# A new order of the set-up work on five engines, and kv in 24 transfers instead of 12

**Trace summary.** One profiled execution on the slowest core, in us unless ns is written; L12 is line 12 of the kernel. 1 busy time (PEld: TensorE's weight loads), 2 busy tenths in 40 slices (PEclk: granted clock), 3 DMA queues, 4 the chain that ended last, 5 costly groups with the idle time before them and its releaser, 6 DMA issues.

```text
span 1304.4 us, 19643 instructions
## 1 busy us (share of the span) xinstructions
PE 1284.8 (99%) x5642; PEld 1055.2 (81%) x5642; DVE 981.8 (75%) x1736; ACT 908.5 (70%) x1574; POOL 415.8 (32%) x323
## 2 busy tenths in 40 slices
PE   7899999999999999999999999999999999999998
PEld 5678888888888888888888888888888888888886
DVE  5886877867778778687786786877868777778765
ACT  3667777677777777677777766777767767776765
POOL 4945043152240431522405315134053151340400
PEclk8999999999999999999999999999999999999999
DMA  9000001000000000000100100000001000000000
GB/s 379 18 17 25 25 8 32 8 24 24 10 31 16 16 32 8 24 24 8 32 16 16 32 8 24 24 8 32 11 21 30 11 24 24 8 24 8 17 17 9
DMA packets 17935, 36.81 MB, mean 28 GB/s; under 512 B 3456, under 2 KB 3584, under 8 KB 17280
## 3 DMA queue, kind: packets, MB, share of 16 engines
q1 hardware_dynamic: 17632, 36.54, 8.4%
q10 hardware_dynamic: 288, 0.07, 0.0%
HBM read 30.22 MB, written 6.39 MB: 28 GB/s over the span
## 4 chain that ended last, share of the span: by engine, by line
PE 97%; DVE 1%; ACT 1%; DMA 1%; SPq 0%; POOL 0%; issue 0%
PE ps_y L811 14%; PE ps_y L815 14%; PE ps_y L812 14%; PE ps_h L815 13%; PE ps_h L811 13%; PE ps_h L812 13%; PE ps_x L811 2%; PE ps_x L815 2%; PE ps_x L812 2%; PE ps_s L811 2%; PE ps_s L815 2%; PE ps_s L812 2%; DMA q_raw<-qT 1%; PE ps_y L873 0%; DVE parts_max L639 0%; DVE g_lo L710 0%
## 5 line engine op out<-in xcount | busy, mean ns | idle before, releaser
L710 DVE SCALAR_TENSOR_TENSOR g_lo<-ps_h,g_hi 128x512 fp32r<-128x512 f32 x384 | 262.4, 689 | 191.1 <-ACT g_hi L516 185.9
L377 POOL TENSOR_TENSOR s_sb<-s_sb,max_sb 128x512 f32<-128x512 f32 x138 | 179.1, 1336 | 682.9 <-DMA max_sb<-max_row 682.9
L520 ACT ACTIVATE g_full<-ps_h 128x512 f32<-128x512 f32 x384 | 229.8, 599 | 189.4 <-PE ps_h L815 178.7
L516 ACT ACTIVATE g_hi<-ps_h 128x512 fp32r<-128x512 f32 x384 | 226.2, 596 | 151.9 <-PE ps_h L815 151.3
L815 PE MATMUL ps_y<-g_lo,down_hi 128*128 128x512 f32 x768 | 299.4, 390 | 2.7 <-DVE g_lo L710 2.7
L811 PE MATMUL ps_y<-g_hi,down_hi 128*128 128x512 f32 x768 | 299.3, 390 | 0.0
L812 PE MATMUL ps_y<-g_hi,down_lo 128*128 128x512 f32 x768 | 299.0, 389 | 0.0
L720 DVE TENSOR_TENSOR g_lo<-g_full,g_hi 128x512 fp32r<-128x512 f32 x384 | 263.0, 690 | 43.7 <-ACT g_hi L524 37.0
L815 PEld LDWEIGHTS ps_y<-g_lo,down_hi 128*128 128x128 f32 x768 | 144.3, 188 | 33.7 <-DVE g_lo L710 3.6
L389 POOL TENSOR_TENSOR exp_sum<-exp_sum,s_sb 128x512 f32<-128x512 f32 x92 | 140.2, 1524 | 90.4 <-ACT s_sb L497 89.5
L812 PEld LDWEIGHTS ps_y<-g_hi,down_lo 128*128 128x128 f32 x768 | 144.4, 188 | 30.1
(11 more groups left out here) (167 smaller groups left out, 1720.4 us busy)
## 6 DMA issues: line engine op xcount, KB each, us to landing
kv_raw<-kvT SPq DMA_DIRECT2D x12, 512.0 KB, 7.1
inv_sb<-inv_row SPq DMA_DIRECT2D x24, 256.0 KB, 3.2
outT<-out_sb SPq DMA_DIRECT2D x24, 256.0 KB, 2.0
q_raw<-qT SPq DMA_DIRECT2D x23, 256.0 KB, 2.7
max_sb<-max_row SPq DMA_DIRECT2D x23, 256.0 KB, 3.1
w_raw<-w_out SPq DMA_DIRECT2D x1, 1024.0 KB, 8.5
w_raw<-w_in SPq DMA_DIRECT2D x1, 1024.0 KB, 10.5
g_full<-w_in1T SPq DMA_DIRECT2D x1, 1024.0 KB, 12.5
```

The lines of the kernel that those rows point to most:

```text
L377: nc.gpsimd.tensor_tensor(s_sb[:, c, :], s_sb[:, c, :], max_sb[:], ALU.subtract).then_inc(diff_done, 1)
L516: nc.scalar.activation(g_hi[:, f % RING, :], ps_h[:, f % RING, :], ACT.Relu).then_inc(act_done, 1)
L520: nc.scalar.activation(g_full[:, f % RING, :], ps_h[:, f % RING, :], ACT.Gelu_apprx_sigmoid).then_inc(act_done, 1)
L710: nc.vector.scalar_tensor_tensor(g_lo[:, f % RING, :], ps_h[:, f % RING, :], 0.0, f32(g_hi[:, f % RING, :]), ALU.max, ALU.subtract).then_i ...
```

**Old kernel.**

| | before |
|---|---|
| median of 3 runs | 1304.22 us (1303.91 to 1305.03) |
| profiled execution: its own time | 1306.2 us |
| profiled execution: span | 1304.4 us |
| TensorE (PE) busy | 1284.8 us, 99% |
| VectorE (DVE) busy | 981.8 us, 75% |
| ScalarE (ACT) busy | 908.5 us, 70% |
| GpSimd (POOL) busy | 415.8 us, 32% |
| TensorE on the chain that ended last | 97% |
| PE busy, 0 to 40 us | 29.38 of 40 us |
| PE busy, 80 to 100 us | 19.96 of 20 us |

**Task.**

```python
kv_pool = kv.reshape(B, H // 4, 4, W // 4, 4, C).mean(axis=(2, 4))
k = v = kv_pool.reshape(B, -1, C) @ w_sr
s = (q @ k.transpose(0, 2, 1)) / np.sqrt(C)
a = np.exp(s - s.max(-1, keepdims=True))
a /= a.sum(-1, keepdims=True) + 1e-09
x = a @ v
h = x @ w_in
x = (np.maximum(h, 0.0) + alpha * np.minimum(h, 0.0)) @ w_out
h = x @ w_in2
out = (h * (1.0 / (1.0 + np.exp(-1.702 * h)))) @ w_out2
```

**Modification.** kv comes in 24 transfers of 32 keys (before: 12 of 64 keys) through a ring of 12 buffers (before: 6), of the same size together. w_in1T is loaded ahead of w_in1. On VectorE the running maxima of tile 0 stand behind the pooling, and the search for the maximum of tile 1 is spread over the first chunks of tile 0. On TensorE the scores of tile 1 come two steps later, and the mix is made in other portions between the attention products. On GpSimd the low parts of the first layer are made in turns, and the subtraction of tile 1's maximum stands ahead of the low parts of the second layer. On ScalarE the casts of weights are in other places.

```diff
-KV_KEYS = 64
-KV_RING = 6
+KV_KEYS = 32
+KV_RING = 12
...
-    FIRST_SUMS_AT = 4
-
-    W2_HI_AT = {0: 0, 1: 1, 2: 2, 3: 3, 4: 4, 5: 5, 6: 6, 7: 7}
+    FIRST_MAX_AT = (4, 5, 6)
+    FIRST_SUMS_AT = 8
+
+    W2_HI_AT = {3: 0, 4: 1, 5: 2, 6: 3, 7: 4, 8: 5, 10: 6, 11: 7}
...
# SyncE
-                if c == 1:
+                if c == 3:
                     sp.dma_start(q0_raw[:], qT[:, 0:TOK]).then_inc(q0_in, DMA)
-                if c == 4:
+                if c == 9:
                     sp.dma_start(q_raw[:], qT[:, TOK:2 * TOK]).then_inc(q_in, DMA)
             sp.dma_start(w_raw[1][:], w_out1).then_inc(w_in[1], DMA)
+            sp.dma_start(w_in1T_sb, w_in1T).then_inc(w_in[2], DMA)
             sp.dma_start(w_raw[0][:], w_in1).then_inc(w_in[0], DMA)
-            sp.dma_start(w_in1T_sb, w_in1T).then_inc(w_in[2], DMA)
...
# GpSimd
-            keys_values_lo(0)
             pool.wait_ge(q_hi_made, 1)
             nc.gpsimd.tensor_tensor(q0_lo[:], q0_raw[:], f32(q0_hi[:]), ALU.subtract).then_inc(q_split, 1)
-            keys_values_lo(1)
-            queries_lo(1)
-            for c in range(2, KC):
+            for c in range(KC):
                 keys_values_lo(c)
+                if c == 1:
+                    queries_lo(1)
...
-            for i in range(PIECES):
-                first_up_lo(i)
-            for i in range(PIECES):
-                first_down_lo(i)
+            first_up_lo(0)
+            first_up_lo(1)
+            first_down_lo(0)
+            first_up_lo(2)
+            first_down_lo(1)
+            first_up_lo(3)
+            first_down_lo(2)
+            first_down_lo(3)
+            subtract_max(0)
             for i in range(PIECES):
                 second_up_lo(i)
+            queries_lo(2)
             for i in range(PIECES):
                 second_down_lo(i)
-            subtract_max(0)
-            queries_lo(2)
             sum_exponentials(0)
...
# ScalarE
-                nc.scalar.copy(max_row0[:], ps_y2[:]).then_inc(max_row0_made, 1)
+                nc.scalar.copy(max_row0[:], ps_x[:]).then_inc(max_row0_made, 1)
...
+            first_queries_hi(0)
             for c in range(KC):
-                if c < 2:
-                    first_queries_hi(c)
                 keys_values_hi(c)
                 if c == 1:
+                    first_queries_hi(1)
                     begin_max()
-                if c >= 2:
-                    scores_to_sbuf(0, c - 2)
-            first_up_hi(0)
+                if c >= 3:
+                    scores_to_sbuf(0, c - 3)
+            scores_to_sbuf(0, KC - 3)
             scores_to_sbuf(0, KC - 2)
-            first_up_hi(1)
-            first_up_hi(2)
             max_to_sbuf()
...
-                if c == KC - 2:
-                    first_up_hi(3)
-            for i in range(PIECES):
-                first_down_hi(i)
+                if c in (1, 3):
+                    first_up_hi(c // 2)
+            first_down_hi(0)
+            first_up_hi(2)
             attended_hi(0)
-            scores_to_sbuf(0, KC - 1)
+            first_down_hi(1)
+            first_up_hi(3)
             act.wait_ge(mix_mul, 1)
             nc.scalar.copy(mix_hi[:], mix_ps).then_inc(mix_hi_made, 1)
-            for f in range(LAG):
-                relu_hi(0, f)
-                second_hi(W2_HI_AT[f])
+            relu_hi(0, 0)
+            first_down_hi(2)
+            relu_hi(0, 1)
+            first_down_hi(3)
+            relu_hi(0, 2)
+            scores_to_sbuf(0, KC - 1)
...
# VectorE
             def tile(t, attend, score):
                 for f in range(LAG, CH):
                     relu_lo(t, f)
+                    if first(t) and f == LAG:
+                        chunk_max(0, KC - 1)
+                    if first(t) and f in FIRST_MAX_AT:
+                        token_max(0, FIRST_MAX_AT.index(f))
...
-            first_max_at = {7: 1, 9: 2}
             for c in range(KV_CHUNKS):
...
-                if c in first_max_at:
-                    first_chunk_max(first_max_at[c])
-                if c == 2:
+                if c == 5:
...
-            first_chunk_max(KC - 3)
+            first_chunk_max(1)
             last_keys_lo()
-            first_chunk_max(KC - 2)
-            first_chunk_max(KC - 1)
+            for c in range(2, KC):
+                first_chunk_max(c)
             first_token_max()
+            chunk_max(0, 1)
...
-            chunk_max(0, 1)
             chunk_max(0, 2)
             attended_lo(0)
-            chunk_max(0, 3)
-            chunk_max(0, 4)
-
             dve.wait_ge(sums0_made, 1)
             first_sums_turned()
             relu_lo(0, 0)
-            chunk_max(0, 5)
+            chunk_max(0, 3)
+            relu_lo(0, 1)
+            chunk_max(0, 4)
+            relu_lo(0, 2)
             dve.wait_ge(mix_hi_made, 1)
             nc.vector.tensor_tensor(mix_lo[:], mix_ps, f32(mix_hi[:]), ALU.subtract).then_inc(mix_split, 1)
-            token_max(0, 0)
-            relu_lo(0, 1)
-            token_max(0, 1)
-            relu_lo(0, 2)
-            token_max(0, 2)
...
# TensorE
             def mix(j):
                 if j == 0:
-                    pe.wait_ge(max_row0_made, 1)
+                    pe.wait_ge(scores_out, KC - 1)
...
-                if 1 <= c < KC - 1:
-                    scores(0, c - 1)
+                if c >= 3:
+                    scores(0, c - 3)
             first_scores(KC - 1)
-            scores(0, KC - 2)
+            scores(0, KC - 3)
...
+            scores(0, KC - 2)
             pe.wait_ge(col_max_done, 1)
-            pe.wait_ge(scores_out, KC - 1)
...
-                step = nc.tensor.matmul(ps_y2[:, cols(b)], col_max[:, b:b + 1].broadcast_to([P, P]), ident[:], start=True,
+                step = nc.tensor.matmul(ps_x[:, cols(b)], col_max[:, b:b + 1].broadcast_to([P, P]), ident[:], start=True,
...
-            for j in range(4):
+            for j in range(CH // 2):
                 mix(j)
-            for c in range(4):
+            for c in range(KC):
                 first_attend(c)
-                for j in range(4 + 3 * c, 7 + 3 * c):
-                    step = mix(j)
-            step.then_inc(mix_mul, 1)
-            first_sums(0)
-            first_attend(4)
-            first_sums(1)
-            first_attend(5)
-            for c in range(2, 5):
-                first_sums(c)
-            first_sums(5).then_inc(sums0_made, 1)
-            scores(0, KC - 1)
+                if c < 4:
+                    for j in range(CH // 2 + 2 * c, CH // 2 + 2 * c + 2):
+                        step = mix(j)
+                    if c == 3:
+                        step.then_inc(mix_mul, 1)
+                if c >= 2:
+                    first_sums(c - 2)
+            first_sums(KC - 2)
+            first_sums(KC - 1).then_inc(sums0_made, 1)
             for f in range(LAG):
                 up(0, 0, f)
+            scores(0, KC - 1)
```

**After the run.** Change in run time: +0.16%.

The changed kernel takes 1307.32 us (median of 20 runs, 1306.67 to 1308.00), the kernel before 1304.32 us (20 runs beside them, 1303.04 to 1306.80). The ratio is 1.0016, with a 95% interval of 1.0010 to 1.0022: slower by 0.16%, outside the range of the prediction and on the other side. Executions of the kernel before fall into two clusters, near 1304.1 and near 1306.3 us (its trace, 1306.2 us, is of the upper one), so that its median wanders between 1304.2 and 1306.3 us from one set of runs to the next, while those of the changed kernel form one.

What follows compares the result with a forecast made beforehand. TensorE was taken as the bound from the second tile on, the pooling of kv in the first 80 us. A set-up gain of 4.5 minus 0.3 us, net 4.2, gave 1300.0 us, 8 times in 10 between 1297.0 and 1303.0.

Steps and rivals of the forecast that it cites:

- a gain of 4.5 us in the set-up: First 80 us: with two running maxima out of VectorE's pooling loop, the attention products were to come 4.5 us earlier.
- 0.3 would be given back in tile 0: First tile: the moved maximum search and GpSimd's earlier subtractions were to cost 0.3 us of the 4.5 gained.
- The kv was to be in by about 18.5 us: Set-up, DMA: 6.3 MB of kv and 0.5 MB of queries at about 415 GB/s, started at 2 us.
- The pooling was to end at about 19.8 us: Set-up, VectorE: 24 halves in about 15 us, begun near 4.5 us, ending 4.7 us earlier than 24.51.
- more transfers cost nothing: Set-up, kv loads: SyncE needs about 0.43 us per issue, less than the 0.6 us in which 256 KB arrive.
- run behind the pooling: First 80 us: the work waits on VectorE's pooling of kv, which ended only at 24.51 us.
- The copy of the maximum row and the attention products: End of set-up: the copy was to move from 31.66 to about 27.2 us, the attention products by the same 4.5.
- The first attention product of tile 0: Tile 0, TensorE: maximum row in at about 59 us, this product at 62 against 65.91.
- the strongest against me: Tile 0: GpSimd waits for the maximum row, delivers late, TensorE stands some 7 us, 1307 us; slower had chance 0.08.

**Why the prediction was wrong.**

The prediction was 1300.0 us (1297.0 to 1303.0), by a gain of 4.5 us in the set-up of which 0.3 would be given back in tile 0. Measured were 1307.32 us against 1304.32, ratio 1.0016 (1.0010 to 1.0022).

The main cause: the change puts GpSimd's subtraction of tile 1's maximum ahead of the low parts of the second layer. GpSimd then idles 9.45 us for the maximum row and carries its work into the second half of tile 0, until 88.3 us instead of 79.4. There VectorE casts and subtracts out of SBUF, which mostly takes 1.45 and 1.69 us beside GpSimd instead of 0.43 and 0.69. TensorE needs 26.25 us from the start of the second layer to tile 1 instead of 23.55, and the lead of 2.7 us that it still had at 77 us was gone by 104 us. With most of GpSimd's last sums left out, nothing else changed, this stretch took 23.55 us again and the kernel 1304.98 us, 2.34 us less; with GpSimd's low parts of w_in2 alone back ahead of the subtraction 23.58 us, and the kernel 1305.66.

The second cause is the size of the kv transfers: with 12 of 64 keys again the changed kernel took 1305.96 us, 1.36 us less, and in the kernel before the 24 transfers alone cost a factor of 1.0013 (1.0003 to 1.0022). No run takes both causes away and nothing else, so that their sum, 3.7 us, isn't shown.

The forecast and the measurement are 7.3 us apart. By the traces the set-up gained 2.5 us less than the 4.5 counted, and tile 0 and the start of tile 1 gave back 2.5 us instead of 0.3 (from a lead of 1.96 us to 0.57 behind at the last product), 2.2 more. The remaining 2.6 us are mostly (2.3) the distance of the traced executions from the medians: the rows on which the forecast was built, its stalls among them, are of an execution of 1306.2 us, and the gain was subtracted from a median of 1304.2.

Point by point:

- The kv was to be in by about 18.5 us, at 415 GB/s from 2 us on. This term of the set-up failed. The last transfer landed at 21.87 us, and at 20.41 in the kernel before: from 2 to 12 us DMA moved 342 GB/s, and 379 before; from 12 to 20 us it moved 387 with 256 KB a transfer against 417 with 512 KB.
- The pooling was to end at about 19.8 us, 24 halves in 15 us. It ended at 22.57. Half of 2.34 us for a half-sized pair was nearly right: such reductions come every 0.6 us where their data lie ready. But from 13 us on each waited for its transfer, one in 0.68 us. The sentence that more transfers cost nothing looked only at the issues, 0.43 us each, and took it that 256 KB arrive as fast as halves of 512. (Its sum wasn't exact either: from 4.5 us on, 15 us end at 19.5, and 12 times 1.17 us are 14.)
- The work of the set-up was said to run behind the pooling. That was only half true. With the maxima moved behind the pooling alone, in the kernel before, the pooling ended 3 us earlier and the kernel took 1305.83 us, no better: VectorE then waited 4.03 us for the last keys, which TensorE and ScalarE delayed with the scores of tile 1. With those scores two steps later as well it took 1303.42 us, ratio 0.9990 (0.9981 to 0.9999). The two moves gain only together; I had credited the first alone and not priced the second.
- The copy of the maximum row and the attention products were to come 4.5 us earlier. They came 1.96 us earlier.
- The first attention product of tile 0 was put at about 62 us, against 65.91. It came at 60.30; the row was in at 57.67 instead of 59 us. That this came out better than forecast is luck, as the set-up was 2.5 us short: TensorE had got there 8.5 us ahead, because the stalls and the half clock of before had gone, then stood 2.86 us and 0.97 us, and ran nine matmuls about 0.43 instead of 0.23 us apart, at half clock (granted clock 0.50), which cost 1.7 us. And this lead was counted as gained for good.
- Of the lead, 0.3 us were to be given back in tile 0. This is the step that failed in kind: all of the lead was given back. I had named the way as the strongest against me, and its 1307 us were the time measured, but that is luck too: it had GpSimd's data come too late, with a stand of TensorE of 7 us in the second half, and so got a chance of 0.08. No wait of TensorE there was for GpSimd's data; its two waits for VectorE were 0.69 and 0.54 us. It was GpSimd's being busy that cost, through the length of VectorE's operations, and for that the trace of before had its evidence: the three small copies of the maximum search took 2.56 us there beside GpSimd, and 0.56 in the changed kernel, where it idles.

The Trainium skill has the rule (SBUF — State Buffer, "Who interferes with whom"): a VectorE instruction with two SBUF inputs contends with a GpSimd instruction that reads SBUF, and one with at most one SBUF input, outside the two-port modes, does not. The traces agree: the second layer's subtraction out of SBUF goes from 0.69 to 1.69 us beside GpSimd, while the first layer's, one input of which is in PSUM, stays at 0.68. The cast and the small copies have one SBUF input and were longer too; in which mode they ran no trace here shows.

Moving GpSimd's low parts of w_in2 back ahead of the subtraction gave 1305.66 us; attention products of tile 0 two chunks later as well, 1304.29; and kv in 12 transfers besides, 1303.19 us, ratio 0.9983 (0.9973 to 0.9992), faster than both kernels. Exponentials later still took 1303.50 us: what was a wait for ScalarE became one for VectorE. The later products without GpSimd's edit gave 1306.87 us, little, since TensorE then stood in the second half instead.

Open: the kernel before has executions near 1304.1 and near 1306.3 us, and all its traces are of 1305.19 us or more. Two of them, 1.0 us apart, differ by one cast (0.43 or 1.51 us) beside GpSimd's sums. Of the 3.0 us between the medians, 1.0 is the distance of the changed kernel's 1307.3 from the upper cluster, and traces show 0.6 of it (spans 1305.0 and 1304.4); the rest is that the changed kernel has no lower cluster. The mean granted clock fits that: 0.997 or more in every execution of before below 1304.7 us that has it on record (48 of 111), 0.996 in the others, 0.995 or 0.996 in all 20 of the changed kernel. So the fast executions of before seem to be spared a stretch of half clock, which the changed kernel always has; but none was traced, and this is argued, not shown.

**What to carry to other kernels.**

Before moving work on GpSimd to another time, look at what VectorE does at that time: work that was free beside operations with a PSUM input (0.68 us with it and without) more than doubled the length of those that read two tiles of SBUF (0.69 to 1.69 us), and no wait of TensorE or VectorE named GpSimd. What shows it is the mean length of one group of instructions in two stretches. A lead won on one engine ends at the next thing that did not move as far (here a row that goes through DRAM, 3.5 us earlier where TensorE was 8.5), so follow it to the loop before counting it. An engine that is 100% busy can still be paced by the transfers that it works through: compare the distance of its operations with what they take where the data lie ready (0.68 against 0.6 us). And halving the transfers was not free: they moved 387 to 393 GB/s instead of 413 to 418.

**What the runs showed of the hardware.**

- VectorE beside a busy GpSimd, 128x512 fp32: two SBUF inputs, 0.69 us becomes up to 1.69; a cast SBUF to SBUF, 0.43 becomes up to 1.51; one input in PSUM, 0.67 to 0.69 us in both cases; copies of 32x16, three in 0.56 us, become 1.07, 2.56 or 3.35 us.
- Whether a 0.43 us cast starts in a pause of GpSimd (0.14 us between two sums) or 0.05 us after it is settled by 0.1 us; the two executions of the kernel before that differ in this were 1.0 us apart.
- TensorE's rows were 0.43 us apart instead of 0.23, the granted clock 0.50 instead of 1.00 (its lower level, 1.2 GHz, against 2.4), after every stand of about 2 to 5 us in tile 0 (1.98 to 5.08), and in three kernels also after two stands of 0.4 to 1.0 us close together at the division. After the stand of 1.85 us in the kernel before it came in each of its five traces, and in none of the traces of the kernels with 32 keys alone, the maxima moved alone, or maxima and scores moved, which had the same stand. These three are known by one trace each, two of them of the fastest execution of its kernel (1305.10 and 1305.14 us), so that a difference between the kernels isn't shown.
- kv in pieces of 256 KB moved at 387 to 393 GB/s from 12 to 20 us (seven traces), in pieces of 512 KB at 413 to 418 (ten traces).
